# Asking for the next job's token rows behind the fourth block of a product in place of the first

**Profile.** The page is one execution under the profiler, slowest core; times in us unless marked ns, Lnnn a source line. Parts: engine busy times, 40 slices in busy tenths (PEclk is TensorE's granted clock), DMA queues, the critical chain, the costliest instruction groups (busy, mean ns, idle before and its releaser), DMA issues. The chain is left out here.

```text
span 1116.2 us, 22135 instructions
## 1 busy us (share of the span) xinstructions
PE 1094.6 (98%) x7402; PEld 974.5 (87%) x7403; DVE 769.0 (69%) x1409; ACT 609.4 (55%) x1445; POOL 361.5 (32%) x361
## 2 busy tenths in 40 slices
PE   8999999999989999999999999999999999999997
PEld 7666666666689999999999899999999999999997
DVE  7788888888785655566557875575579674674762
ACT  6878878788765655565555752342344442441440
POOL 6987888878430111011104203010012002000002
PEclk9999999999989999999999999999999999999999
DMA  4455645544248876787577341331331334331312
GB/s 129 124 172 176 195 142 148 171 138 123 71 123 210 216 194 169 192 218 210 154 196 208 86 136 56 111 102 52 111 107 40 117 106 149 107 106 47 112 41 99
DMA packets 207780, 149.66 MB, mean 134 GB/s; under 512 B 12446, under 2 KB 203550, under 8 KB 207718
## 3 DMA queue, kind: packets, MB, share of 16 engines
q1 hardware_dynamic: 203910, 133.80, 42.9%
q0 software_dynamic: 3568, 14.82, 4.4%
q10 hardware_dynamic: 240, 0.23, 0.1%
HBM read 128.29 MB, written 20.53 MB: 133 GB/s over the span
## 5 line engine op out<-in xcount | busy, mean ns | idle before, releaser
L2176 PE MATMUL qb<-BH,l_WH 128*128 128x448 f32 x504 | 184.7, 366 | 0.6 <-DVE quads L1982 0.6
L2177 PE MATMUL qb<-BL,l_WH 128*128 128x448 f32 x504 | 184.1, 365 | 0.0
L2178 PE MATMUL qb<-BH,l_WL 128*128 128x448 f32 x504 | 184.1, 365 | 0.0
L1878 ACT ACTIVATE l_WH<-stream 128x384 fp32r<-128x384 f32 x209 | 100.5, 515 | 124.5 <-PE ob L2199 102.3
L2114 POOL TENSOR_TENSOR quads<-quads 128x448 f32<-128x448 f32 x24 | 30.7, 1278 | 377.5 <-DVE quads L1982 377.5
L1982 DVE TENSOR_TENSOR quads<-qb,quads 128x448 f32<-128x448 f32 x168 | 100.0, 619 | 63.6 <-PE qb L2178 62.6
L1978 DVE TENSOR_TENSOR l_WL<-stream,l_WH 128x384 fp32r<-128x384 f32 x209 | 121.8, 601 | 20.0 <-ACT l_WH L1878 20.0
L856 ACT ACTIVATE PR<-sc,negmax 112x448 f32<-112x448 f32 x192 | 121.1, 646 | 13.7 <-DVE negmax L564 12.5
L1712 PE MATMUL yb<-HH,W2H 128*128 128x256 f32 (+1 forms) x384 | 113.0, 294 | 0.4 <-DVE W2L L1652 0.4
L2197 PE MATMUL ob<-l_WH,GH 128*128 128x384 f32 x336 | 112.5, 335 | 0.4 <-DVE Y L2062 0.4
L2199 PE MATMUL ob<-l_WH,GL 128*128 128x384 f32 x336 | 112.3, 334 | 0.0
(11 more groups left out here) (279 smaller groups left out, 2541.8 us busy)
## 6 DMA issues: line engine op xcount, KB each, us to landing
raw<-in_moe_w_dram SPq DMA_DIRECT2D x68, 384.0 KB, 5.2
stream<-in_moe_w_dram SPq DMA_DIRECT2D x48, 512.0 KB, 4.7
stream<-w_sums SPq DMA_DIRECT2D x92, 192.0 KB, 2.4
w_sums<-Sb SPq DMA_DIRECT2D x12, 768.0 KB, 6.3
stream<-in_moe_w_out_dram SPq DMA_DIRECT2D x48, 192.0 KB, 2.4
stream<-in_moe_w_val_dram SPq DMA_DIRECT2D x36, 192.0 KB, 2.6
stream<-in_moe_w_gate_dram SPq DMA_DIRECT2D x33, 192.0 KB, 2.5
raw<-in_q_dram SPq DMA_DIRECT2D x24, 224.0 KB, 3.3
```

The costliest lines, as they stand in the source:

```text
L2176: nc.tensor.matmul(bank, wh, bh, start=(k == 0), stop=False)
L2177: nc.tensor.matmul(bank, wh, bl, start=False, stop=False)
L2178: mm = nc.tensor.matmul(bank, wl, bh, start=False, stop=(k == 2))
```

**Timings so far.**

| what | value |
| --- | --- |
| time, median of 3 runs | 1116.87 us (1115.94 to 1117.55) |
| profiled execution: its own time | 1117.71 us |
| profiled execution: span | 1116.2 us |
| TensorE busy (matmul) | 1094.6 us, 98% of the span |
| VectorE, ScalarE, GpSimd busy | 769.0, 609.4, 361.5 us |
| GpSimd's index copies of the eight jobs start at | 327.66, 361.91, 398.12, 438.45, 475.32, 511.35, 551.71, 587.90 us |
| TensorE's waits from 340 to 606 us | 1.1 us, 2 times, for the low part of W1; weight loads 1.5 us, 2 times, for the same |

**Reference program.**

```python
out = np.zeros((N, D), dtype=np.float32)          # N = 1792 tokens, D = 768
for e in range(E):                                # E = 8, F = 1024
    mask = expert_idx == e
    if not mask.any():
        continue
    h = np.maximum(x[mask] @ w1[e], 0.0)
    out[mask] = gate_w[mask, None] * (h @ w2[e])
```

**Patch.** GpSimd waits for the fourth finished block of the job's first product, in place of the first, before it copies the next job's index, issues the three gathers and stores the ids of the next job.

```diff
             with pool.Fori(0, n_jobs) as j:
                 pool.wait_ge(x_turned, KD * (j + 1))
                 pool.wait_ge(ids_out, 16 * (j + 1))
-                pool.wait_ge(h_done, SPLIT + F1 * j + 1)
+                pool.wait_ge(h_done, SPLIT + F1 * j + 4)
                 nc.gpsimd.tensor_copy(c.index[:, :], c.indices[:, bass.ds(column_of(pool, j + 1), GATHERS)]).then_inc(index_in, 1)
                 pool.wait_ge(index_in, j + 1)
                 pool.sem_inc(x_asked, 1)
                 fetch_rows(nc, c, x_rows)
                 store_ids(j + 1)
```

**Predicted.** The prediction took TensorE to bound the experts, with no work removed. Six short jobs waiting 1.3 us each for late rows add 7.8 us, the two long jobs nothing: 1124.5 us, range 1117 to 1132.

**Effect.** Run time went up by 2.8%.

| | before | after |
| --- | --- | --- |
| time, median of 5 runs | 1117.55 us | 1149.42 us |
| ratio, 95% interval | | 1.028, 1.0265 to 1.0295 |
| profiled execution: time, span | 1117.71, 1116.2 us | 1144.52, 1143.0 us |
| mean granted TensorE clock | 0.996 | 0.988 |

The change makes the kernel 2.8% slower, some 32 us. The profiled execution is the quickest of the five after (1144.52 to 1151.0 us), so its trace accounts for the 26.8 us between the two spans, not for all of the 32.

What follows compares the result with a forecast made beforehand.

Steps and rivals of the forecast that it cites:

- the bound: Experts: TensorE bounds them and hardly waits from the second job on, so any wait there is added to the end.
- the move: Index copy, gathers and id store go back three blocks of the first product, 2.12 us each, 6.4 us in all.
- the deadline: First transpose of the rows, fifth job: 16.7 us behind the index copy before, 10.3 us left behind the moved copy.
- the landing time: Third gather, fifth job: lands up to 6.9 us after issue, so copy to scaled rows takes 11.6 us, 1.3 too much.
- the same stand for all short jobs, none for the long ones: Second product's first transposes: six short jobs wait 1.3 us each, 7.8 us; two long jobs have 1.4 us more, just enough.
- A cost that is the same for each block of delay: Rival for the request behind the third block: gathers disturb loads or engines, two thirds of the 32 us remain, 1139 us.
- the store of the ids: Rival for the id store moved alone: store or GpSimd's work there disturbs the engines, part of 32 us, over 1122 us.
- The case of no loss: Gathers away from early weight loads land in 4.9 us, no transpose waits, two W1 waits go: 1115.5 us.

**Why the direction was right and the size was wrong.**

**The main cause.** The change asks for the next job's rows three blocks, some 6.4 us, later, at a place where four weight loads, 1.8 MB together, are issued beside the gathers. The slowest gather of each job then lands after 7.2 to 9.3 us, and the rows are ready up to 3.8 us after TensorE wants to turn them. With the request left behind the fourth block and those four loads held until the rows had landed, the gathers landed in 4.1 to 4.7 us and the kernel took 1115.74 us, against 1149.42 us with the change and 1117.27 us before in the same comparison. Lateness and competition are both needed: in the kernel before, too, loads ran beside the gathers and a job's slowest took up to 8.2 us from the second job on, but there the rows lay ready 3.7 to 5.5 us before VectorE came to scale them.

The Trainium skill says in "DMA: Bandwidth & Descriptors", section "Issuing engines are not separate DMA queues", that DMAs from ScalarE, SyncE or GpSimd run on the same 16 DMA engines and interleave. The traces agree: the landing of GpSimd's gathers fell from 8.3 us (fifth job) to 4.4 us when SyncE's loads were held.

**Right: the bound, the move and the deadline.** The prediction had TensorE bound the experts and pay for late rows in full, and the waits show it: seven waits for the scaled rows, 20.3 us. It gave the rows 10.3 us from the moved index copy to the transposes, which was close, too: TensorE was ready for them 10.5 us behind the copy in the fifth job.

**Wrong: the landing time, taken from one job at the old place.** The sum took 6.9 us for the last gather, the slowest landing of the fifth job before, and got a stand of 1.3 us. After the change it measured 8.3 us in that job, and the stand 2.81 us. Two things were wrong with the 6.9 us. The fifth job was one of the quicker ones: in the kernel before, the slowest gather of a job took 6.2 to 9.0 us, 7.5 us in the mean of eight. And the new place is slower: 7.2 to 9.3 us after, 8.5 us in the mean. In the seven jobs that stood, the slowest landings took 8.2 us more in all than in the same jobs before; so by an estimate some 12 of the 20.3 us would have come with each job's old landing already. The prediction did say that the gathers would meet other weight loads, and that 1 us more would double the wait, but it kept the 6.9 us as its likeliest case. SyncE's queue before the change shows, in the fifth job, three W1 loads beside the gathers at the old place, and two W2 loads and two W1 loads from 481.67 to 487.08 us, just where the moved request comes:

```profile
476.40 4.61 SPq L1424 DMA_DIRECT2D raw<-in_moe_w_dram  x3
481.67 0.37 SPq L1429 DMA_DIRECT2D stream<-in_moe_w_dram  x1
...
487.08 1.68 SPq L1424 DMA_DIRECT2D raw<-in_moe_w_dram  x1
```

**Wrong: the same stand for all short jobs, none for the long ones.** The forecast was 1.3 us for each of the six jobs with 256 columns, 7.8 us in all, and nothing for the two with 294. The six stood 2.68 to 3.82 us; of the two long ones one stood 1.26 us, the other not at all.

**Left out: the clock.** The prediction had no term for TensorE's clock, which puts it at nothing. Behind four of the stands the granted clock fell to 0.50, 1.2 GHz, for about 17 us in all, and TensorE was busy 8.7 us longer for the same matmuls. With 22 transposes of the identity, which nothing uses, put into the wait of each job the clock stayed at 1.00 through the jobs, and the kernel took 1143.24 us in place of 1149.42 us, although the two long jobs paid for transposes that they had no wait for. The Trainium skill describes this in "TensorE: Matmul & The Clock Gate", section "HAM oscillation — how this bites in real kernels": in a kernel whose groups of matmuls wait for DMA in between, the slow clock comes back behind the wait. The trace agrees in part: it came back behind four of the seven stands, at a cost of 8.7 us, and not behind the other three.

**The two parts against the measurement.** 18.1 us more idle and 8.7 us more busy make the 26.8 us between the profiled spans. The medians differ by 5 us more, of which the clock explains little: the granted clock of the five runs after is 0.986 to 0.988, so near the profiled run's 0.988 that it makes some 2 us at most (an estimate, 0.002 of 1149 us). What was longer in those runs no trace shows.

**The rivals.** A cost that is the same for each block of delay is ruled out: with the request behind the third block the kernel took 1127.09 us, a third of the loss where two thirds of the delay remain. So is the store of the ids: with it alone moved behind the fourth block the kernel took 1117.16 us.

**The case of no loss** was given too little thought. The prediction put it at a landing of 4.9 us, with 1115.5 us once TensorE's two waits for W1 are gone (1116.87 us less their 1.1 us would be 1115.8). That case is real, only not at this place as the loads stand: with the loads held the median landing is 4.4 us, these two waits are gone, and the time is 1115.74 us.

**What to carry to other kernels.**

Before a prefetch is moved, read from the queue of the other loads what will be issued around its new place, and take the landing time from a stretch with such neighbours and from all jobs, not from one job at the old place (6.9 us in the fifth job, 9.0 us in the first). Where a prefetch has little time left, it can help to hold those loads behind it that are needed later: here that took the kernel from 1149.42 to 1115.74 us. And when a forecast has TensorE stand as long as here (the clock fell behind stands of 2.14 to 3.82 us, though not behind each), it needs a second term for the clock, which cost nearly half as much again as the stands themselves (8.7 beside 20.3 us).

**What was not expected of the hardware.**

The length of a stand alone did not tell whether the clock would fall: it fell behind one of 2.14 us (request behind the third block) and not behind ones of 2.68 and 2.81 us (behind the fourth). Landings were not longest at the latest place either: behind the third block the median landing was 8.8 us and the longest 9.8 us, behind the fourth 7.1 and 9.3 us, behind the first 6.5 and 8.2 us, and 4.4 and 4.7 us with the loads held.
